# Gate logits from 32-column weights in four column quarters, added up by one matmul with a 0/1 matrix

### What is the reference?

```python
x = np.ascontiguousarray(attn_out.transpose(0, 2, 1, 3)).reshape(B * S, H * D)   # 4608 x 512
logits = x @ w_gate + modality_bias[modality_id]                                 # 4608 x 8
e_idx = np.argmax(logits, axis=1)
probs = softmax(logits); gate_w = probs[arange(N), e_idx]
for e in range(8):
    out[mask] = gate_w[mask] * (np.maximum(x[mask] @ w1[e], 0) @ w2[e])           # mask: e_idx == e
h = np.maximum(out @ w_in, 0); result = (h * h) @ w_out
```

### What does the change do?

The gate's operands swap places: a quarter of 32 weight columns (8 not zero) is now held and the transposed x moves past it, each of the four 128-row parts of x into partitions 32m to 32m+31 of the bank. ScalarE copies the 128x128 of partial sums to SBUF, and one matmul holds them as weights while the 0/1 matrix `pick` of 8 columns moves past, which gives 128 tokens x 8 logits. This last matmul stands after the outputs of the same step. GpSimd builds `pick` at the start.

```diff
+CG = P // KD
...
-        POOL_SETUP, SETUP, ZEROED = 8, 12, RING + 2
+        POOL_SETUP, SETUP, ZEROED = 9 + KD, 12, RING + 2
...
+            pool.memset(pick[:], 0.0).then_inc(s_pool0, 1)
+            pool.wait_ge(s_pool0, 6)
+            for m in range(KD):
+                pool.affine_select(out=pick[:], in_=pick[:], compare_op=ALU.not_equal, fill=1.0, base=-CG * m,
+                                   pattern=[[-1, EXPERTS]], channel_multiplier=1).then_inc(s_pool0, 1)
+                pool.wait_ge(s_pool0, 7 + m)
...
+            def logit_parts(t):
+                act.wait_ge(parts_done, t + 1)
+                if t > 0:
+                    act.wait_ge(logits_done, t)
+                act.activation(parts_sb[:], ps_route[:, 3 * P:4 * P], ACT.Copy).then_inc(parts_ready, 1)
...
                 if t + 1 < TILES:
                     keys_t(t + 1)
+                if t > 0:
+                    logit_parts(t - 1)
...
             x_rows(TILES - 1)
+            logit_parts(TILES - 1)
             softmax_sum(TILES - 1)
...
                 for m in range(KD):
-                    ins = mm(ps_route[:, 2 * P:3 * P], xt_a[:, m, :], wg_sb[:, m, :], start=(m == 0), stop=(m == KD - 1))
-                ins.then_inc(logits_done, 1)
+                    ins = mm(ps_route[m * CG:(m + 1) * CG, 3 * P:4 * P], wg_sb[:, m, 0:CG], xt_a[:, m, :], start=True, stop=True)
+                ins.then_inc(parts_done, 1)
+
+            def add_logits(t):
+                pe.wait_ge(parts_ready, t + 1)
+                mm(ps_route[:, 2 * P:2 * P + EXPERTS], parts_sb[:], pick[:], start=True, stop=True).then_inc(logits_done, 1)
...
                 outputs(t)
+                if t > 0:
+                    add_logits(t - 1)
 
             transpose_x(TILES - 1)
             ranks(TILES - 2)
             gate_logits(TILES - 1)
+            add_logits(TILES - 1)
             ranks(TILES - 1)
```

More of the change, by code:

```diff
@@ L141, in routed_network @@
         logits = sb("logits", [P, EXPERTS])
+        pick = sb("pick", [P, EXPERTS])
+        parts_sb = sb("parts_sb", [P, P])
         down8 = sb("down8", [P, EXPERTS])
@@ L256, in routed_network @@
         x_transposed, xt_ready, logits_done = sem("x_transposed"), sem("xt_ready"), sem("logits_done")
+        parts_done, parts_ready = sem("parts_done"), sem("parts_ready")
         route_step = sem("route_step")
```

### What did one profiled run look like?

How to read it: one execution, slowest core, us unless ns; L and a number is a source line. 1 busy time by engine, 2 the same in 40 slices (tenths; PEclk the granted TensorE clock), 3 DMA queues, 4 the chain that set the end, 5 groups by cost and what they waited for, 6 DMA issues and landing times.

```text
span 1502.1 us, 24960 instructions
## 1 busy us (share of the span) xinstructions
PE 1483.3 (99%) x8553; PEld 1244.9 (83%) x8554; DVE 563.6 (38%) x1308; ACT 433.7 (29%) x805; POOL 120.6 (8%) x134
## 2 busy tenths in 40 slices
PE   8999998999999999999999999999999999999999
PEld 7999987888888888887888888888888888888887
DVE  6657765522225222224432232322223232232322
ACT  4445552311113211113432232222223222232222
POOL 3333321100000000000000000000000000000000
PEclk9999999999999999999999999999999999999999
DMA  9899837511111111113301010100101010010000
GB/s 201 208 220 221 179 92 250 182 44 47 42 42 42 42 42 42 45 68 99 112 8 50 1 56 0 56 0 0 56 0 56 0 52 4 0 56 0 28 0 28
DMA packets 151289, 100.33 MB, mean 67 GB/s; under 512 B 117084, under 2 KB 125440, under 8 KB 151232
## 3 DMA queue, kind: packets, MB, share of 16 engines
q1 hardware_dynamic: 142416, 71.77, 18.2%
q0 software_dynamic: 7952, 27.68, 5.1%
q10 hardware_dynamic: 864, 0.14, 0.1%
HBM read 68.71 MB, written 30.85 MB: 66 GB/s over the span
## 4 chain that ended last, share of the span: by engine, by line
PE 98%; DMA 1%; DVE 0%; ACT 0%; issue 0%; SPq 0%; POOL 0%; POOLq 0%; DVEq 0%; ACTq 0%
PE bank L1080 90%; PE bank L1262 2%; PE bank L1233 1%; PE bank L1098 1%; PE bank L1106 1%; PE bank L1130 1%; PE bank L1311 1%; PE bank L1089 0%; DMA y_in<-y_rows 0%; DMA y_rows<-y_sb,meta 0%; DMA x_sorted<-x_row,place_i 0%; DMA x_in<-x_sorted 0%; DVE xt_l L889 0%; DVE scores_sb L843 0%; ACT L557 0%
## 5 line engine op out<-in xcount | busy, mean ns | idle before, releaser
L1080 PE MATMUL bank<-x2t_h,w2nd 128*128 128x512 f32 x1152 | 378.0, 390 | 1.2 <-DVE x2t_l L1041 1.2
L1080 PE MATMUL bank<-w2nd,sq_h 128*128 128x512 f32 x1152 | 357.0, 391 | 0.0
L1048 DVE TENSOR_TENSOR sq<-relu 128x512 f32<-128x512 f32 x144 | 99.7, 692 | 520.2 <-ACT relu L695 520.1
L1080 PEld LDWEIGHTS bank<-x2t_h,w2nd 128*128 128x128 f32 x1152 | 216.9, 188 | 46.6 <-issue 1.4
L1080 PEld LDWEIGHTS bank<-w2nd,sq_h 128*128 128x128 f32 x1152 | 214.5, 188 | 45.8 <-issue 2.5
L695 ACT ACTIVATE relu<-bank 128x512 f32<-128x512 f32 x144 | 86.2, 599 | 552.7 <-PE bank L1080 552.7
L1080 PE MATMUL bank<-x2t_l,w2nd 128*128 128x512 f32 x576 | 224.6, 390 | 0.0
L1080 PE MATMUL bank<-w2nd,sq_l 128*128 128x512 f32 x576 | 224.3, 389 | 0.0
L1080 PEld LDWEIGHTS bank<-x2t_l,w2nd 128*128 128x128 f32 x576 | 108.5, 188 | 22.6
L1080 PEld LDWEIGHTS bank<-w2nd,sq_l 128*128 128x128 f32 x576 | 108.1, 188 | 22.7
L1080 PE MATMUL bank<-w_h,xt_h 128*128 128x512 f32 x296 | 120.2, 406 | 2.1 <-DVE xt_l L889 2.1
(11 more groups left out here) (156 smaller groups left out, 1614.6 us busy)
## 6 DMA issues: line engine op xcount, KB each, us to landing
x_in<-x_sorted SPq DMA_DIRECT2D x37, 260.0 KB, 2.6
y_in<-y_rows SPq DMA_DIRECT2D x36, 256.0 KB, 3.4
out<-out_sb SPq DMA_DIRECT2D x36, 256.0 KB, 2.1
qkv<-in_k SPq DMA_DIRECT2D x32, 256.0 KB, 3.6
qkv<-in_q SPq DMA_DIRECT2D x32, 256.0 KB, 4.6
qkv<-in_v SPq DMA_DIRECT2D x32, 256.0 KB, 4.9
w_raw<-in_moe_w POOLq DMA_DIRECT2D x4, 2048.0 KB, 11.2
w_raw<-in_moe_w SPq DMA_DIRECT2D x16, 256.0 KB, 4.5
```

The source lines that it names most:

```text
L1048: dve.tensor_tensor(sq[:, c % 2, :], relu2[:, c % 2, :], relu2[:, c % 2, :], ALU.mult).then_inc(sq_ready, 1)
L1080: return nc.tensor.matmul(*args, skip_group_check=True, **kw)
```

### How long did it take before?

| | before |
|---|---|
| median of 3 runs | 1503.77 us |
| the profiled execution, its own time | 1503.64 us |
| its span | 1502.1 us |
| TensorE busy (matmul) | 1483.3 us, 99% |
| VectorE busy | 563.6 us, 38% |
| ScalarE busy | 433.7 us, 29% |
| GpSimd busy | 120.6 us, 8% |
| mean granted clock of TensorE | 0.995 |

### What did the forecast say?

TensorE was taken to bound the first stage; a new ring of 6.13 us against 6.10 adds 1 us over 35 steps, the serial end some 0.7 us, giving 1505.5 us, range 1497 to 1512.

### What happened to the run time?

Run time stayed within half a per cent, down by 0.2%.

The changed kernel takes 1501.43 us (median of 20 runs, 1497.56 to 1503.60) against 1503.53 us (20 runs, 1501.89 to 1506.88) before: ratio 0.998, 95% interval 0.9973 to 0.9988. Run once more beside the experiments it gave 1502.01 us (10 runs) and a ratio of 0.9986 (0.9975 to 0.9998). So it is faster, by about 2 to 4 us in the first comparison and by 0.3 to 4 us in the second. The profiled execution took 1501.64 us; its span is 1499.8 us and the mean granted clock 0.997.

A forecast was written before the change was run, and what follows sets the result against it.

The forecast's parts named there:

- a ring: First stage: late logits make adding, one-hot rows, ranks, gate, state and outputs set the step, TensorE standing 0.43 us at the ranks.
- The sum of the ring: First-stage step after the change: 1.73 + 1.33 + 0.5 + 2.57 us, together 6.13 against 6.10 before.
- the sign: Step forecast slightly longer, 6.13 against 6.10 us; chances faster by over 0.3% 0.18, within 0.58, slower 0.24.
- adding to ranks: From the adding matmul's start: 0.4 us to VectorE's read, 1.28 to one-hot rows, 0.05 to TensorE, 1.73 in all.
- ranks to gate: Span of the step from the ranks' first load to the gate, 1.33 us, read from the old trace (154.07 to 155.40).
- state and outputs 2.57: Span of the step after the gate, 2.57 us, read from the old trace (156.50 to 159.07).
- The chain to the one-hot rows: From VectorE's read of the logits to the one-hot rows ready: 1.28 us, as before the change (157.71 to 158.99).
- The gate: Gate matmuls on TensorE: 0.5 us instead of 1.10, by comparison with the state's 16 matmuls at 0.55 us.
- the case for faster: Gate's four quarters truly run side by side: gate about 0.27 us, step 5.9, time 1497; faster by over 0.3%, chance 0.18.
- The adding matmul: The added matmul that forms the logits behind the outputs costs TensorE about 0.2 us per step.
- GpSimd's setup is hidden: GpSimd's setup at the start was claimed to be hidden; no size given.
- 35 equal steps, and 0.7 us for the serial end: First stage: 35 steps add 1 us; at its serial end the bare copy and extra matmul add some 0.7 us.

### Why was the prediction wrong?

**What bounds the stage: right.** The prediction said that after the change the step is set by a ring: adding matmul, logits, one-hot rows, ranks, gate, state and outputs. The trace shows the ranks released by the one-hot rows. With the adding matmul moved ahead of the state's matmuls of the outputs that wait vanished, the step fell from 5.90 to 5.78 us and the time by 4.8 us.

**The sum of the ring: wrong, and this turned the sign.** It said 6.13 us, 0.03 more than the old step of 6.10, and 5.90 was measured. Term by term: adding to ranks 1.73 forecast, 1.63 measured (160.87 to 162.50); ranks to gate 1.33 and 1.54; gate 0.5 and 0.36; gate's end to adding 2.57 and 2.37 (158.50 to 160.87). So three terms were too long, by 0.10, 0.14 and 0.20, and one too short, by 0.21. Ranks to gate and the gate nearly cancel (1.83 forecast, 1.90 measured), and that is luck.

The failing step is the other large term, "state and outputs 2.57", with the 0.10 of the chain beside it. The 2.57 us, read from the old trace, end where the scores begin, and the scores use another shape of weights (64 rows) than the matmuls before them. In the old trace the state's matmuls of the outputs begin at 157.99 and the scores 1.08 us later, at 159.07:

```profile
157.99 0.97 PEld L1080 LDWEIGHTS bank<-q_t,state_sb 128*128 128x128 f32 x8 [0.17 <-issue]
...
159.07 0.97 PEld L1080 LDWEIGHTS bank<-q_t,k_t 64*128 64x128 f32 x16
```

The adding matmul has the shape of its predecessors, 128x128, and its loads follow at their pace: it begins 0.88 us after them. In a run whose four gate matmuls shared one quarter, so that the adding matmul had 32 rows, it began 1.09 us after them, and the 0.2 us were back.
The Trainium skill, TensorEngine Tiling (Array Packing), Key Properties, says that changing the tiling mode drains the engine. By that rule the traces agree: 1.08 and 1.09 us where the shape changes, 0.88 where it does not, and 0.17 us of idle loader ahead of the gate, which is most of the 0.21 us by which ranks to gate grew.

**The chain to the one-hot rows: 1.28 us forecast, 1.14 measured.** Its last operation took 0.23 us instead of 0.37. In the step that was read before the change a scatter of GpSimd, recorded from 158.01 to 159.02, lay over it (158.62 to 158.99); after the change none does. But the overlap alone is not the cause: with the adding matmul ahead of the state's matmuls a scatter (152.32 to 153.33) lay over the same operation (153.10 to 153.33) and it took 0.23, and in the kernel before 13 operations under a scatter took 0.23 and 15 took 0.37 or 0.38. The cause is open.

**The gate: forecast 0.5 us, and 0.27 in the case for faster; measured 0.36.** The quarters do overlap: with all four matmuls in one quarter the gate took 0.99 us and the kernel 1526.92 us. The case for faster (quarters side by side, a step of 5.9 us, 1497 us) had the right cause. Its step was met by luck, as the gate gave only part of it and the other terms the rest, and its time was not met (1501.43 us).
The Trainium skill, same page, says under Key Properties that different tiles can load weights and multiply in parallel, and under Theoretical Speedup gives up to 4x where a dimension is 32 or less. The trace agrees in kind: 0.99 to 0.36 us is 2.8x.

**The adding matmul: 0.2 us of TensorE forecast; 0.22 measured where it stands in the middle of the outputs, 0.12 behind them.** There its own work replaces part of the gap ahead of the scores: from the state's matmuls to the scores it is 1.09 us without it and 1.21 with it.

**"GpSimd's setup is hidden": not shown.** The 0/1 matrix takes GpSimd 1.5 us, VectorE's setup begins at 4.53 instead of 3.02 and the first scores at 10.47 instead of 10.03. Another trace of before has 10.61, so this lies within what the start varies by.

**35 equal steps, and 0.7 us for the serial end: both mis-sized.** The ordinary step fell by 0.20 us, which over 35 steps would be 7.0, but between the first and the last ranks only 5.3 us were saved (205.4 to 200.1): three steps of 5.01 us gained nothing, and the last but one grew from 5.07 to 5.36. The last two intervals between ranks together, with the serial end in them, took 8.62 instead of 8.43 us, 0.19 more in all.

**From the stage to the end.** The prediction carried a change of the step to the time one to one. Where the experts begin the lead was 5.1 to 5.3 us, and the median time fell by 2.1 us (3.0 by the ratio). At the third tile of x 1.5 to 1.7 us of the lead were gone. In both traces of the changed kernel TensorE waited there, 1.73 and 1.38 us: the load of that tile stands behind eight padding stores, seven of which wait for the last scatter to land, and this took 5.0 to 5.4 us instead of 3.2. The load left 15.1 to 15.6 us after the last scatter instead of 13.4 to 13.7. In all five traces with the change a transfer of 16 KB of instructions ran in the midst of that scatter, in the three traces of the kernel before none did; in the changed kernel the scatter's last three packets began just as it ended (at 4.06 us after the issue, with the transfer's end at 4.08). So the times say that the scatter's tail stood behind it, but no run moved that transfer by itself. Moving seven stores behind the load removed the wait and made one of 8.7 us for the next tile, beside the weights' load; the kernel took 1509.96 us.

The rest of the loss comes where the dense stage begins; after that the lead hardly changes. At the end of the experts it is 2.9 to 4.0 us, at the first transposes of the dense stage's loop 0.5 to 2.9 (780.61 and 778.85 us before, 778.40 and 777.75 changed), at the end of the span 0.8 to 2.9. Between 684 and 700 us TensorE waited for the experts' results (y_in) 0.5, 1.5 and 0.3 us in the three traces of the kernel before and 2.5 and 2.2 in the changed one; these are the rows of the first trace of each:

```profile
PE bank L1302 <- DMA y_in<-y_rows: 0.5, 1, 0.5
```

```profile
PE bank L1328 <- DMA y_in<-y_rows: 2.5, 2, 1.7
```

The granted clock differs there too: its mean from 685 to 700 us was 0.82, 1.00 and 0.89 before and 0.89 and 0.77 after, that is, TensorE ran at the lower of its two levels (1.2 instead of 2.4 GHz) for a part of it, around its idle times. How much of it belongs to the change is not shown, as the traces of one kernel differ by as much.

The main cause of the measured outcome: the gate's quarters run side by side and save 0.74 us of each ordinary step (1.10 to 0.36); the changes of shape, the adding matmul and 0.20 us of standing at the ranks give 0.54 back. The 0.20 us left make 5 us by the end of the stage; the passage to the experts takes 1.5 us or more, the passage to the dense stage some more, and 2 to 3 us reach the end. The range of 1497 to 1512 us held the time, but no change or a little slower was the forecast, and a little faster came. That the forecast of 1505.5 us lies only 4 us off is partly luck: at the start of the experts it was already off by 6.8 us (1.7 us later forecast, 5.1 earlier measured), and the two passages gave some of that back.

### What carries over to other kernels?

When a small matmul is made cheaper but its result comes later, write the new ring with each term from a row, and see at each border whether the neighbour has the same shape of weights: a span read from an old trace holds the gap of its old neighbour. Put the late matmul as early as its input allows: here one move was worth more than the change itself (4.8 us against 2.1). A lead gained in one stage has to pass the DMA chain that opens the next; moving one transfer back in that chain can put it beside a larger one. When a DMA lands late, look in the queues' rows for a transfer that the kernel did not ask for, such as its own instructions.

### What did the runs show that was not expected?

- Float32 matmuls with 32 columns of weights in four quarters take 0.36 us for eight records of 128 moved columns, 0.99 us in one quarter, and 1.10 us with 128 columns of weights. The narrower load alone saved a tenth.
- The last scatter landed 3.2 us after its issue in three traces of one kernel and 5.0 to 5.4 us in five traces of its variants, and in those five a 16 KB transfer of instructions (queue q8) ran in the midst of the scatter's packets.
- Where the experts begin, after TensorE had stood idle several times (1.43, 0.51 and 1.46 us in the first trace), its granted clock fell to the lower level, and how long varies: in three traces of the kernel before the mean over 228 to 300 us was 0.95, 0.98 and 0.95, and the second tile's transposes followed the first by 10.6, 9.1 and 10.6 us (239.52, 238.19 and 241.77 us).
